# SwiGLU kernel with dynamic convolution: output matmuls on all 128 rows of TensorE between gate and value matmuls on 64-row halves

**Profile.** How to read it: one execution, slowest core, us unless ns; L and a number is a source line. 1 busy time by engine, 2 the same in 40 slices (tenths; PEclk the granted TensorE clock), 3 DMA queues, 4 the chain that set the end, 5 groups by cost and what they waited for, 6 DMA issues and landing times.

```text
span 1273.4 us, 32479 instructions
## 1 busy us (share of the span) xinstructions
PE 1259.5 (99%) x13544; PEld 1244.2 (98%) x13544; DVE 1004.1 (79%) x1520; ACT 660.9 (52%) x1422; POOL 44.7 (4%) x75
## 2 busy tenths in 40 slices
PE   8999999999999999999999999999999999999998
PEld 6889999999999999999999999999999999999998
DVE  6989988888788888788787787877777877877643
ACT  4555555565446555445564455554455554455543
POOL 1000000000000000000000000000000000000000
PEclk8999999999999999999999999999999999999999
DMA  9101321221211212212212212212112112121010
GB/s 288 45 19 52 109 61 38 69 66 48 69 48 48 69 50 64 57 41 67 70 45 70 57 39 69 69 45 70 55 41 70 52 62 57 42 66 39 14 39 14
DMA packets 19734, 76.29 MB, mean 60 GB/s; under 512 B 3212, under 2 KB 4876, under 8 KB 19464
## 3 DMA queue, kind: packets, MB, share of 16 engines
q1 hardware_dynamic: 18764, 72.78, 19.0%
q10 hardware_dynamic: 828, 1.47, 0.5%
HBM read 38.06 MB, written 12.58 MB: 40 GB/s over the span
## 4 chain that ended last, share of the span: by engine, by line
PE 93%; DVE 3%; DMA 1%; ACT 1%; issue 1%; ACTq 0%; POOL 0%; DVEq 0%
PE up_ps L804 60%; PE out_ps L844 23%; PE out_ps L848 10%; DMA raw<-in_moe_w_val 1%; DVE h L686 1%; PE up_ps L753 1%; DVE prod L224 1%; DVE y L226 1%; DVE h_lo L711 0%; ACT xn L409 0%; DMA taps<-in_weight_gen 0%; ACTq L372 0%; ACT xn L401 0%; POOL inv_rms L336 0%; ACT silu L469 0%
## 5 line engine op out<-in xcount | busy, mean ns | idle before, releaser
L804 PE MATMUL up_ps<-xT,w_hi 64*128 64x512 f32 x4608 | 815.9, 390 | 1.6 <-DVE h L686 0.8
L804 PEld LDWEIGHTS up_ps<-xT,w_hi 64*128 64x128 f32 x4608 | 535.9, 184 | 8.7 <-issue 3.0
L804 PE MATMUL up_ps<-xT,w_lo 64*128 64x512 f32 x2304 | 507.5, 387 | 0.0
L844 PE MATMUL out_ps<-wo,h_hi 64*128 64x384 f32 x3072 | 461.6, 354 | 2.0 <-DVE h_lo L711 1.1
L848 PE MATMUL out_ps<-wo,h_lo 64*128 64x192 f32 x3072 | 437.4, 247 | 0.0
L686 DVE TENSOR_TENSOR h<-up_ps,silu 128x512 f32<-128x512 f32 x384 | 264.5, 689 | 187.2 <-ACT silu L469 185.1
L487 ACT ACTIVATE h_hi<-h 128x512 fp32r<-128x512 f32 x380 | 239.9, 631 | 329.4 <-DVE h L686 329.3
L848 PEld LDWEIGHTS out_ps<-wo,h_lo 64*128 64x128 f32 x3072 | 368.5, 187 | 0.4
L844 PEld LDWEIGHTS out_ps<-wo,h_hi 64*128 64x128 f32 x3072 | 363.8, 184 | 3.4 <-DVE last L638 1.5
L469 ACT ACTIVATE silu<-up_ps 128x512 f32<-128x512 f32 x384 | 228.7, 595 | 243.1 <-PE up_ps L804 236.9
L711 DVE TENSOR_TENSOR h_lo<-h,h_hi 128x512 fp32r<-128x512 f32 x384 | 263.3, 686 | 35.2 <-ACT h_hi L487 34.8
(11 more groups left out here) (76 smaller groups left out, 305.8 us busy)
## 6 DMA issues: line engine op xcount, KB each, us to landing
x_buf<-in_x SPq DMA_DIRECT2D x30, 960.0 KB, 4.7
xT<-xT SPq DMA_DIRECT2D x90, 256.0 KB, 3.8
result<-last SPq DMA_DIRECT2D x32, 384.0 KB, 2.3
taps<-in_weight_gen SPq DMA_DIRECT2D x1, 3136.0 KB, 20.8
raw<-in_moe_w_gate SPq DMA_DIRECT2D x3, 384.0 KB, 9.5
raw<-in_moe_w_val ACTq DMA_DIRECT2D x3, 384.0 KB, 11.2
last<-in_moe_w_out SPq DMA_DIRECT2D x1, 1152.0 KB, 18.8
x_first<-in_x SPq DMA_DIRECT2D x2, 384.0 KB, 7.7
```

The lines of the kernel that those rows point to most:

```text
L804: mm = nc.tensor.matmul(ps[:, banks, :], w[rows, s, cols], xT[rows, t, s, part, :], start=(at == 0), stop=ends)
L844: nc.tensor.matmul(out_ps[:, j, 0:2 * D], h_hi[rows, g % HB, cols], wo[rows, g, :, :].rearrange("p a d -> p (a d)"), start=(g == 0 and k < ...
```

**Starting point.**

| what | before |
|---|---|
| median of three runs | 1276.21 us |
| this profiled execution, span | 1273.4 us |
| PE busy | 1259.5 us (99%), 13544 matmuls |
| PE weight loads busy | 1244.2 us (98%) |
| VectorE busy | 1004.1 us (79%) |
| ScalarE busy | 660.9 us (52%) |
| chain that ended last | PE 93%, VectorE 3% |
| of it: up_ps L804, out_ps L844, out_ps L848 | 60%, 23%, 10% |
| granted TensorE clock after the first fortieth | 0.9 or more of full speed in each slice |

**Reference program.**

```python
xn = x / rms * rms_g                      # 16384 x 192
g = xn @ w_gate                           # 192 -> 1536
silu = g * (1.0 / (1.0 + np.exp(-g)))
val = xn @ w_val                          # 192 -> 1536
return (silu * val @ w_out).astype(np.float32)   # 1536 -> 192
```

**Modification.** The output matmuls take one block of 128 rows each, for one token group j after the other, so that there are half as many: in each run 16 instead of 32, of the same 384 and 192 columns. The waits on `bank_left` between the quarters of a run go, with `project_two`; the count that `bank_left` gains per run stays 8. The gate and value matmuls and the transposes of x keep their 64 rows. The transposes, which stood behind the first quarter of an output run, now stand behind the whole run.

```diff
-            def project_two(T, f, k):
-
-                turn = 2 * FB * T + 2 * f + k
-                if not (isinstance(turn, int) and turn < 2):
-
-                    pe.wait_ge(bank_left, 2 * (turn - 1))
-                for g in (f, f + 1):
-                    for part in range(2):
-                        for m in range(2):
-                            j = (k + 2 * m) % J
-                            rows, cols = slice(m * DB, (m + 1) * DB), slice(j * P, (j + 1) * P)
-                            if part == 0:
-                                nc.tensor.matmul(out_ps[:, j, 0:2 * D], h_hi[rows, g % HB, cols],
-                                                 wo[rows, g, :, :].rearrange("p a d -> p (a d)"),
-                                                 start=(g == 0 and k < 2), stop=False, skip_group_check=True)
-                            else:
-                                mm = nc.tensor.matmul(out_ps[:, j, 0:D], h_lo[rows, g % HB, cols], wo[rows, g, 0, :],
-                                                      start=False, stop=(g == FB - 1 and k >= 2), skip_group_check=True)
-                                if g == f + 1:
-                                    mm.then_inc(bank_left, 1)
-
             def project(T, f, turned=None):
 
                 pe.wait_ge(h_lo_done, FB * T + f + 2)
-                for k in range(J):
-                    project_two(T, f, k)
-                    if k == 0 and turned is not None:
-                        pe.wait_ge(silu_done, FB * T + turn_after(T))
-                        pe.wait_ge(h_done, FB * T + turn_after(T))
-                        pe.wait_ge(xn_done, 2 * J * (T + 2))
-                        turn_x(T + 1, 1 - turned, pair(turned, f + 4))
+                for j in range(J):
+                    cols = slice(j * P, (j + 1) * P)
+                    for g in (f, f + 1):
+                        nc.tensor.matmul(out_ps[:, j, 0:2 * D], h_hi[:, g % HB, cols],
+                                         wo[:, g, :, :].rearrange("p a d -> p (a d)"),
+                                         start=(g == 0), stop=False, skip_group_check=True)
+                        nc.tensor.matmul(out_ps[:, j, 0:D], h_lo[:, g % HB, cols], wo[:, g, 0, :],
+                                         start=False, stop=(g == FB - 1), skip_group_check=True).then_inc(bank_left, 1)
+                if turned is not None:
+                    pe.wait_ge(silu_done, FB * T + turn_after(T))
+                    pe.wait_ge(h_done, FB * T + turn_after(T))
+                    pe.wait_ge(xn_done, 2 * J * (T + 2))
+                    turn_x(T + 1, 1 - turned, pair(turned, f + 4))
```

**Outcome.** Run time went up by 8.2%.

| | before | after |
|---|---|---|
| median | 1275.05 us (4 runs) | 1380.46 us (4 runs, 1377.77 to 1382.04) |
| ratio, 95% interval | | 1.082 (1.0807 to 1.0833) |
| profiled execution, span | 1273.4 us | 1379.3 us |
| PE busy | 1259.5 us (99%) | 1342.5 us (97%) |
| weight loads busy | 1244.2 us (98%) | 1109.6 us (80%) |

What follows compares the result with a forecast made beforehand. The prediction took TensorE to bound the kernel throughout: 1276 us, less 48 for fewer weight loads, plus 54 for changes of rows and 24 for waits on the later transposes, gives 1306 us, range 1265 to 1350.

Steps and rivals of the forecast that it cites:

- TensorE bounds the kernel, so what changes there counts in full: Whole kernel: TensorE is 99% busy and the chain lies on it for 93%, so any gain or loss there counts fully.
- Each half-row step needs two loads and is held up by them, a whole-row step needs one; -48 us: Output runs: one 128-row load a step gives back about 0.25 us per run over 192 runs, -48 us.
- A change of rows costs 0.05 to 0.3 us, taken as 0.14; +54 us: Both ends of each output run: 384 changes between 64-row halves and whole array, if the array must empty first, +54 us.
- The transposes' banks come free 0.8 us too late in 30 tiles; +24 us: Transposes moved 1.7 us back: the block needing their banks waits about 0.8 us in 30 tiles, +24 us.
- The sum: Whole kernel: 1276 - 48 + 54 + 24 = 1306 us.
- The range: Whole kernel: 1265 to 1350 us, with chances of 0.17 faster, 0.05 the same, 0.78 slower.

**Why the prediction was wrong: the direction right, the size half of it.**

The forecast was slower, 1306 us (1265 to 1350); the kernel took 1380.46, against 1275.05 before. The main cause of the measured loss is the changes between half rows and whole rows on TensorE: two per output run, 384 in all, at 0.184 us each, 71 us. With whole rows kept and the transposes put ahead of the run, so that nothing waits for them, the kernel still took 1346.76 us, 70.8 more than before. The late transposes add 31 to 34 us. Whole rows give nothing back.

- *TensorE bounds the kernel, so what changes there counts in full.* Right: it is 97% busy after, and the parts measured alone (70.8 and 30.8 us) make 101.6 of 105 us. What the rest of 3 to 4 us is stays open.
- *Each half-row step needs two loads and is held up by them, a whole-row step needs one; -48 us.* This is the step that failed, and the largest error: nothing was gained. A pair of a 384- and a 192-column step takes 0.285 us either way. One extra 64-column step per run (0.027 us of columns) cost 0.136 us as a pair of half rows and 0.128 on whole rows. So the two loads of half rows go side by side and cost no more than the one of whole rows. With the steps of a run ordered by size, neighbours of 192 columns stand 0.110 to 0.113 us apart on whole rows as on half rows, where their columns need 0.080, and those of 384 columns 0.174 and 0.175, where they need 0.160. So there is a floor of about 0.11 us, and besides it 0.014 us that a longer step takes over its columns too. That the floor is the load of 128 fp32r columns is the reading that fits: with the 192-column steps in bfloat16, whose loads are recorded with 95 ns in the mean against 185, they stood 0.087 to 0.093 us apart in the same order. The size of the load was not varied by itself, and what the 0.014 us are is open. The Trainium skill ("TensorE: Matmul & The Clock Gate", section LDWEIGHTS) says that the time of a load goes by its columns, P / 1.2 ns, and not by its rows; for 128 columns that is an estimate of 107 ns. The runs agree in the distance from one fp32r load to the next, 0.108 to 0.112 us with whole rows, and in that rows don't matter; a single load is recorded with 0.185 to 0.19 us, and the bfloat16 steps stood closer than 107 ns. The trace of before had part of the evidence: 0.281 us a pair instead of 0.240 was read as the price of two loads, where a single load that can't hide behind 80 ns of columns gives 0.03 us of it.
- *A change of rows costs 0.05 to 0.3 us, taken as 0.14; +54 us.* Right in kind, too small: 0.184 us from the changed kernel with early transposes and 0.188 with whole rows in 95 of the 192 runs only (1311.93 us). A single whole-row step put into each run of the kernel before gave 0.12 to 0.19 us, by what it is compared with. With gate and value on whole rows as well (half of their products left out), so that about 320 of the 384 changes go, the changed kernel fell from 1380.46 to 1312.56 us. In the trace a change is some 0.10 us behind the last columns in which no load starts, and 0.09 to 0.10 in which the first load is exposed. The Trainium skill ("TensorEngine Tiling (Array Packing)", Key Properties) says that a change of tiling mode drains TensorE; the trace agrees in so far as no load is pulled ahead over a change, but the load then starts 0.07 to 0.08 us before the recorded end of the last matmul, and these ends are modelled.
- *The transposes' banks come free 0.8 us too late in 30 tiles; +24 us.* Right in kind: 22.1 us of recorded waits in 30 tiles. The price was 30.8 us alone, because between the steps 0.89 us are lost where 0.74 are recorded, and the load that follows is exposed for another 0.10. With the transposes one quarter later instead of three, the time stayed (1276.33 us). A slip in the reading made no difference: the last transpose is recorded to 627.17 and not 627.11, which makes the predicted wait 0.75 us.
- *The sum.* With the measured terms it reads 1275 + 0 + 71 + 31 = 1377 us. The gain that wasn't there is 48 of the missing 74 us, the changes 17, the waits 7. That the direction came out was not luck: both losses were named and both were there.
- *The range.* It reached 1350, as if the gain could only be larger or smaller. Without the gain, and with a change at the 0.3 us that the prediction allowed, it would have reached 1276 + 115 + 24 = 1415 us and held the time.

**What to carry to other kernels.**

Keep TensorE in one division of its rows for as long as the work allows: here each change cost 0.18 to 0.19 us, as much as a 384-column step. Joining two half-row matmuls into one of whole rows gained nothing here, where the two already ran side by side. Steps of fp32r never stood closer than about 0.11 us among their like (the columns of some 260 at 2.4 GHz), on whole rows or half, so that a 192-column step had no more to give. Before a producer is moved later, take the slack to its last reader from the trace: here it was 0.82 us, a move of 0.57 was free and one of 1.7 cost 1.0 us a tile.

**What the runs showed of the hardware that had not been expected.**

- Steps of fp32r and bfloat16 by turns lost time, 1303.7 us against 1275: the bfloat16 load was not pulled ahead of the fp32r matmul, and a pair took 0.30 instead of 0.285 us. With the types put apart, two changes of type a run, the kernel took 1282.95 us.
- The weight loads of the transposes were recorded with 138 to 141 ns and a pair of them took 0.06 us, below the 0.11 of an fp32r step; so the floor is one of fp32r loads and not of TensorE's steps in general. Why the transposes' loads are shorter was not tried.
- A matmul with the start flag, into 64 columns of a bank that nobody reads, changed the output. That the flag makes the sums in the bank's other columns begin anew is the reading that fits; the same step without the flag was not run.
